# Attention with unscaled probabilities: inverse row sums taken through DRAM, output rows scaled on GpSimd

## What was changed

Probabilities stay unscaled. GpSimd takes one inverse for all nine columns of row sums; TensorE transposes it within the fourth group of transposes, ScalarE copies it out, SyncE stores it to DRAM in `inv1` and loads it again, spread over the partitions of each head, into the room of `wo_raw`. GpSimd multiplies the copied output rows by it ahead of their store. For that room the load of the first output weights stands behind the last scaling. The high parts of q and k are made by GpSimd instead of ScalarE.

```diff
@@ -82,8 +82,8 @@
 TENSOR_ORDER = (("q", "t0", "v0", "v1", "t1"), ("q", "t2"), ("q", "v2", "v3", "t3"),
                 ("q", "t4", "v4", "t5"), ("q", "v5", "v6"), ("t6", "q", "t7"),
                 ("q", "v7", "v8", "t8"), ("q", "t9"), ("q", "t10", "v9"))
-SCALAR_ORDER = (("e", "t0", "h0", "t1"), ("e", "h1", "t2"), ("e", "t3"),
-                ("e", "t4"), ("e", "v0", "t5", "h2", "t6"), ("e", "t7"),
+SCALAR_ORDER = (("e", "t0", "t1"), ("e", "t2"), ("e", "t3"),
+                ("e", "t4"), ("e", "v0", "t5", "t6"), ("e", "t7"),
                 ("e", "t8"), ("e", "t9"), ("e", "t10", "v1"))
 
 
@@ -99,6 +99,7 @@
         x1 = nc.dram_tensor("x1", (PAIRS, P, S), F32, kind="Internal").ap()
         y1 = nc.dram_tensor("y1", (KT, P, NTOK), F32, kind="Internal").ap()
         w_parts = nc.dram_tensor("w_parts", (4 * FU, P, 7 * 2 * 2 * P), F32, kind="Internal").ap()
+        inv1 = nc.dram_tensor("inv1", (PAIRS, TILES, P), F32, kind="Internal").ap()
         r1 = nc.dram_tensor("r1", (CT // P, P), F32, kind="Internal").ap()
         x1_batches = x1.rearrange("(b t) p s -> b p t s", t=KT)
         y1_tokens = y1.rearrange("t p s -> p t s")
@@ -168,6 +169,10 @@
 
         q0_raw = probs[1][:, 0:2 * S].rearrange("p (h s) -> p h s", h=2)
         q0_hi = probs[1][:, 2 * S:4 * S].rearrange("p (h s) -> p h s", h=2).bitcast(F32R)
+
+
+        inv_all = wo_raw[:, :, :].rearrange("p a d -> p (a d)")[:, 0:S]
+        inv_rows = wo_raw[:, :, :].rearrange("p a d -> p (a d)")[0:TILES, S:S + P]
 
 
         T_BANK, PV_BANK = 6, 7
@@ -213,7 +218,10 @@
         s_sum_eps = sem("s_sum_eps")
         s_inv = sem("s_inv")
         s_copy = sem("s_copy")
-        s_norm = sem("s_norm")
+        s_inv_rows = sem("s_inv_rows")
+        s_inv1 = sem("s_inv1")
+        s_inv_all = sem("s_inv_all")
+        s_scaled = sem("s_scaled")
         s_tr = sem("s_tr")
         s_tr_out = sem("s_tr_out")
         s_pv = sem("s_pv")
@@ -449,7 +457,6 @@
 
             load_part(0)
             load_part(1)
-            load_out_rows(0)
 
             def step(s, par, half, at):
                 if has(at, 1):
@@ -476,9 +483,13 @@
                     for i in range(2):
                         sp.wait_ge(s_x1[i], 48 * KT + 1)
                     load_x(0)
+                if has(at, 1):
+                    sp.wait_ge(s_inv_rows, s)
+                    hold(sp)
+                    sp.dma_start(inv1[s - 1], inv_rows).then_inc(s_inv1, 16)
                 if has(at, 2):
                     p = s - 2
-                    sp.wait_ge(s_pv_out, 2 * (s - 1) + 1)
+                    sp.wait_ge(s_scaled, 2 * (s - 1))
                     hold(sp)
                     xp = x_pair[par]
                     dst = x1[p]
@@ -486,6 +497,13 @@
 
                     sp.dma_start(dst[D:P, FULL * P:S], xp[D:P, 0:LEFT]).then_inc(s_x1[par], 16)
                     sp.dma_start(dst[D:P, 0:FULL * P], xp[D:P, LEFT:S]).then_inc(s_x1[par], 16)
+                if has(at, 1):
+                    sp.wait_ge(s_inv1, 16 * s)
+                    hold(sp)
+                    row = inv1[s - 1].rearrange("t p -> (t p)")
+                    for a in range(2):
+                        sp.dma_start(inv_all[a * D:(a + 1) * D, :],
+                                     row[a * S:(a + 1) * S].partition_broadcast(D)).then_inc(s_inv_all, 16)
 
             attention_steps(sp, step)
 
@@ -537,6 +555,8 @@
                     n = CT // P
                     sp.dma_start(out_tokens[:, c * n:(c + 1) * n, :], y).then_inc(s_out, 16)
 
+            sp.wait_ge(s_scaled, 2 * PAIRS)
+            load_out_rows(0)
             for half in range(2):
                 weights_ahead(half)
             for U in range(UNITS):
@@ -598,7 +618,10 @@
             def transposes(s, par, g, at):
 
                 need = FULL if g < 4 else (TL + 1 if g < 6 else TILES)
-                pe.wait_ge(s_norm, TILES * (s - 1) + need)
+                pe.wait_ge(s_mask, TILES * (s - 1) + need + SLOTS)
+                if g == 4:
+                    pe.wait_ge(s_copy, s)
+                    pe.wait_ge(s_inv, s)
                 if at is None or at < PAIRS or g == 0:
                     pe.wait_ge(s_tr_out, GROUPS * (s - 1) + g + 1)
                 elif g == 1:
@@ -618,6 +641,9 @@
                     cols = [tile_at(i) + FULL * P for i in range(FULL)]
                 for i, col in enumerate(cols):
                     tr = pe.transpose(psum[:, t_bank(at, g), i * P:(i + 1) * P], pr[:, col:col + P], ident[:, :])
+                if g == 4:
+                    tr = pe.transpose(psum[0:TILES, t_bank(at, g), P:2 * P],
+                                      row_inv[:, par * TILES:(par + 1) * TILES], ident[:, :])
                 tr.then_inc(s_tr, 1)
 
             def weighted_values(s, par, half, unit, at):
@@ -835,20 +861,6 @@
                 act.activation(x_pair[par][:, c * HALF:(c + 1) * HALF],
                                psum[:, pv_bank(at, c), 0:HALF], ACT.Copy).then_inc(s_pv_out, 1)
 
-            def hi_part(s, par, n):
-
-
-
-                if n == 0:
-                    act.wait_ge(s_q_raw, s * 16 + 16)
-                    act.activation(q_split[:, 0, :], q_raw[:, :], ACT.Identity,
-                                   scale=q_scale[:, 0:1]).then_inc(s_q_hi, 1)
-                else:
-                    if n == 1:
-                        act.wait_ge(s_k_raw, s * 32 + 32)
-                    act.activation(k_stack[par][:, n - 1, 0, :], k_raw[:, n - 1, :],
-                                   ACT.Copy).then_inc(s_k_hi, 1)
-
             def hi_parts_0(head):
 
                 act.wait_ge(s_raw0[head], 64)
@@ -874,6 +886,11 @@
 
                 act.wait_ge(s_tr, GROUPS * (s - 1) + g + 1)
                 n = 1 if g == 4 else FULL
+                if g == 4:
+                    if has(at, 2):
+                        act.wait_ge(s_inv1, 16 * (s - 1))
+                    act.activation(inv_rows, psum[0:TILES, t_bank(at, g), P:2 * P],
+                                   ACT.Copy).then_inc(s_inv_rows, 1)
                 act.activation(tr_dst(par, g),
                                psum[:, t_bank(at, g), 0:n * P].rearrange("p (i n) -> p i n", i=n),
                                ACT.Copy).then_inc(s_tr_out, 1)
@@ -935,8 +952,6 @@
                             copy_blocks(s, 1 - par, n, at)
                         if what == "v" and has(at, 2):
                             copy_output(s, par, half, n, at)
-                        if what == "h" and (at != 0 or n == 0) and has(at, -1):
-                            hi_part(s, 1 - par, n)
                     if at == PAIRS - 1 and t in (2, 3, 4, 5):
                         squares(0, (0, 2, 1, 3)[t - 2])
                     if at in (PAIRS - 1, PAIRS) and t == 2:
@@ -949,8 +964,6 @@
                             input_hi(0, i)
                     if at == 0 and t == 1:
                         hi_parts_0(1)
-                    if at == 0 and t in (4, 5):
-                        hi_part(s, 1 - par, t - 3)
 
 
             def first_copy(U, a):
@@ -1477,51 +1490,60 @@
             pool.wait_ge(s_setup_v, SETUP)
             pool.wait_ge(s_minus_one, 1)
 
-            def split_pair(s, par):
-
-
-                pool.wait_ge(s_q_hi, s + 1)
+            def split_pair(s, par, half, at):
+
+
+                pool.wait_ge(s_q_raw, s * 16 + 16)
+                if at != 0:
+                    pool.wait_ge(s_stack[1 - par], STACKS * (half + 1 - par))
                 hold(pool)
                 pool.tensor_scalar(q_raw[:, :], q_raw[:, :], q_scale[:, 0:1], 1.0,
                                    ALU.mult, ALU.mult).then_inc(s_q_scaled, 1)
                 pool.wait_ge(s_q_scaled, s + 1)
+                hold(pool)
+                pool.tensor_scalar(q_split[:, 0, :], q_raw[:, :], 1.0, 1.0,
+                                   ALU.mult, ALU.mult).then_inc(s_q_hi, 1)
+                pool.wait_ge(s_q_hi, s + 1)
                 pool.tensor_tensor(q_split[:, 1, :], q_raw[:, :], q_split[:, 0, :].bitcast(F32),
                                    ALU.subtract).then_inc(s_q_lo, 1)
-                pool.wait_ge(s_k_hi, 2 * s + 2)
+                pool.wait_ge(s_k_raw, s * 32 + 32)
+                hold(pool)
+                pool.tensor_scalar(k_stack[par][:, :, 0, :], k_raw[:, :, :], 1.0, 1.0,
+                                   ALU.mult, ALU.mult).then_inc(s_k_hi, 1)
+                pool.wait_ge(s_k_hi, s + 1)
                 pool.tensor_tensor(k_stack[par][:, :, 1, :], k_raw[:, :, :],
                                    k_stack[par][:, :, 0, :].bitcast(F32),
                                    ALU.subtract).then_inc(s_k_lo, 1)
 
-            def inverse(s, par, batch):
-
-                a, b = (0, TL + 1) if batch == 0 else (TL + 1, TILES)
-                cols = slice(par * TILES + a, par * TILES + b)
-                pool.wait_ge(s_mask, TILES * s + b + SLOTS)
+            def inverse(s, par):
+
+                cols = slice(par * TILES, (par + 1) * TILES)
```

(48 more changed lines are left out.)

## The program it belongs to

```python
def attention(q, k, v, tau):
    scores = q @ k.T / sqrt(64)
    thresh = max(scores, axis=-1) - tau
    scores = where(scores >= thresh, scores, -1e9)
    attn = exp(scores - max(scores, axis=-1))
    attn = attn / (sum(attn, axis=-1) + 1e-9)
    return attn @ v
def layer(x, w_gate, w_val, w_out):
    g = x @ w_gate
    return (silu(g) * (x @ w_val)) @ w_out
x = tokens_by_heads(attention(q, k, v, tau))
x = x / sqrt(mean(x * x, axis=-1) + 1e-6) * rms_g
return layer(layer(x, wg1, wv1, wo1), wg2, wv2, wo2)
```

## The kernel as it stood

| | before |
|---|---|
| median of three runs | 1222.53 us |
| lowest, highest | 1222.16, 1222.64 us |
| the profiled execution's own time | 1224.25 us |
| its span | 1222.1 us |
| TensorE matmul busy | 1148.4 us (94%) |
| VectorE busy | 786.3 us (64%) |
| ScalarE busy | 555.9 us (45%) |
| GpSimd busy | 245.6 us (20%) |

### One profiled run, no edit

The page is one execution under the profiler, slowest core; times in us unless marked ns, Lnnn a source line. Parts: engine busy times, 40 slices in busy tenths (PEclk is TensorE's granted clock), DMA queues, the critical chain, the costliest instruction groups (busy, mean ns, idle before and its releaser), DMA issues.

```text
span 1222.1 us, 18966 instructions
## 1 busy us (share of the span) xinstructions
PE 1148.4 (94%) x6584; PEld 997.9 (82%) x6584; DVE 786.3 (64%) x1663; ACT 555.9 (45%) x1023; POOL 245.6 (20%) x297
## 2 busy tenths in 40 slices
PE   4899999997869989999999999999999999999997
PEld 3666666665558978999999999889989999899996
DVE  5788788786767767654575446777866545654542
ACT  4787777776545333442233222454334322432222
POOL 4787787785700000000000000000000000000000
PEclk9999999998989999999999999999999999999999
DMA  6444444443176647562737543397666745555431
GB/s 164 90 115 120 107 116 116 106 116 91 31 258 238 236 178 273 233 247 82 288 138 268 217 171 138 120 344 251 226 246 226 259 153 209 179 194 223 152 131 51
DMA packets 79333, 216.92 MB, mean 177 GB/s; under 512 B 27680, under 2 KB 42016, under 8 KB 70048
## 3 DMA queue, kind: packets, MB, share of 16 engines
q1 hardware_dynamic: 79104, 215.71, 52.0%
q10 hardware_dynamic: 160, 0.30, 0.1%
HBM read 148.93 MB, written 58.20 MB: 169 GB/s over the span
## 4 chain that ended last, share of the span: by engine, by line
PE 79%; DVE 7%; ACT 4%; DMA 4%; issue 3%; POOL 2%; SPq 1%; DVEq 0%; POOLq 0%
PE psum L722 13%; PE psum L723 12%; PE psum L724 12%; PE psum L620 7%; PE psum L641 5%; PE psum L591 4%; PE psum L763 4%; PE psum L764 4%; PE psum L761 4%; PE psum L749 4%; PE psum L748 4%; PE psum L747 4%; ACT probs_t L877 3%; DVE h_raw L1242 1%; DMA r<-rstd 1%
## 5 line engine op out<-in xcount | busy, mean ns | idle before, releaser
L722 PE MATMUL psum<-xs,w_ring 128*128 128x384 f32 x1008 | 346.6, 344 | 23.7 <-DVE three_sum L1242 6.0
L723 PE MATMUL psum<-xs,w_ring 128*128 128x384 f32 x1008 | 343.1, 340 | 0.0
L724 PE MATMUL psum<-xs,w_ring 128*128 128x384 f32 x1008 | 341.7, 339 | 0.0
L722 PEld LDWEIGHTS psum<-xs,w_ring 128*128 128x128 f32 x1008 | 190.4, 189 | 47.8 <-DVE silu L1242 11.7
L723 PEld LDWEIGHTS psum<-xs,w_ring 128*128 128x128 f32 x1008 | 190.5, 189 | 8.2
L724 PEld LDWEIGHTS psum<-xs,w_ring 128*128 128x128 f32 x1008 | 190.6, 189 | 0.0
L983 ACT ACTIVATE h_hi<-h_raw 128x384 fp32r<-128x384 f32 x144 | 75.6, 525 | 249.8 <-DVE h_raw L1273 136.3
L1130 DVE TENSOR_REDUCE neg_max<-psum 128x1 f32<-128x576 f32 x144 | 108.6, 754 | 61.7 <-PE psum L591 61.6
L591 PE MATMUL psum<-k_stack,q_stack 128*128 128x288 f32 (+2 forms) x672 | 128.2, 322 | 17.9 <-DVE q_stack L1117 10.1
L972 ACT ACTIVATE silu<-silu 128x384 f32<-128x384 f32 x108 | 56.5, 523 | 171.6 <-DVE silu L1242 171.6
L620 PE MATMUL psum<-ident,probs 128*128 128x128 f32 x656 | 110.2, 290 | 22.4 <-ACT probs_t L877 20.8
(11 more groups left out here) (91 smaller groups left out, 1681.4 us busy)
## 6 DMA issues: line engine op xcount, KB each, us to landing
w_ring<-w_parts SPq DMA_DIRECT2D x48, 1792.0 KB, 7.4
w_parts<-w_ring SPq DMA_DIRECT2D x24, 1792.0 KB, 6.8
wo_raw<-wo SPq DMA_DIRECT2D x36, 512.0 KB, 7.8
k_raw<-kT SPq DMA_DIRECT2D x30, 288.0 KB, 4.5
q_stack<-q_split SPq DMA_DIRECT2D x60, 144.0 KB, 2.5
w_raw<-wg SPq DMA_DIRECT2D x12, 512.0 KB, 7.9
w_raw<-wv SPq DMA_DIRECT2D x12, 512.0 KB, 8.2
y<-stage SPq DMA_DIRECT2D x3, 1536.0 KB, 7.2
```

What stands on the lines that cost most here:

```text
L722: pe.matmul(dst, w_hi, x_hi, start=(fresh and k == 0), stop=False, skip_group_check=True)
L723: pe.matmul(dst, w_hi, x_lo, start=False, stop=False, skip_group_check=True)
L724: mm = pe.matmul(dst, w_lo, x_hi, start=False, stop=(k == 1), skip_group_check=True)
```

## Timing with the edit

Change in run time: +0.82%.

The changed kernel took 1233.94 us (median of five, 1230.03 to 1235.61) beside 1222.64 us before on the same chip (1222.16 to 1224.21): a ratio of 1.0082, 95% interval 1.0059 to 1.0104, so slower. The ratios here are estimated from all runs and differ a little from the quotient of the two medians (1.0092 here). The profiled execution took 1233.94 us, its span is 1231.8 us, 9.7 longer than that of before.

What follows compares the result with a forecast made beforehand. TensorE was taken to bound the attention loop (17.55 of 18.19 us a step). Start -4, loop +2 and end +7 gave about +5, shaded to +4: 1226.5 us, 8 times in 10 between 1218 and 1233.

Steps and rivals of the forecast that it cites:

- The direction, slower: Whole kernel: slower by over 0.2%, chance 0.55; within 0.2%, chance 0.2.
- TensorE sets the loop's pace: Attention loop: TensorE is busy 17.55 of an 18.19 us step, so removing ScalarE and GpSimd work doesn't end its waits.
- the rival by which the freed time closes that idle: Loop: most of TensorE's 0.64 us idle a step closes, some 9 us back, near 1217 us; chance of faster 0.25.
- +2 us over the loop: Loop, fourth group of transposes: one more transpose and a ScalarE copy add 0.1 to 0.2 us a step, about +2 us.
- Shading the sum down: Whole sum: lowered from about +5 to +4 us, since ScalarE's freed time must help somewhere.
- -4 us at the start: Start: about 2.5 us from output weights no longer ahead of the first stacked q, 1.5 from transposes not awaiting GpSimd.
- +7 us at the end: End of attention: later first normalisation, inverses' trip with last multiplications, and output weights ahead of the weight load, together +7 us.
- The first normalisation: End: GpSimd scales pair 13 before the weight parts, delaying this normalisation by about 1.5 us.
- The trip of the inverses and the scaling of the last pair: End: last output rows wait for the inverses' trip through DRAM and two multiplications, near +2.7 us.
- The output weights' issue and their 512 KB: End: issued on SyncE ahead of the weight load, they add about 0.4 us of issue and 2.3 for 512 KB.
- Nothing for the layers behind: Layers after the attention: the sum held only start, loop and end terms, with none for these layers.

## Afterwards

### Why the prediction was right or wrong

The main cause of the slowdown: at the end of the attention the last pairs' scaling on GpSimd, with the spread of their inverses that feeds it, delays the last store of attention rows, and the weights that the first layer waits for stand behind that store in one queue. ScalarE goes on with the third weight part at 361.51 us instead of 353.64. With the scaling of only the last three pairs and the spread of their inverses left out, and the other thirteen pairs and the late output weights kept, the kernel took 1223.32 us, 0.9998 of the time before (0.9988 to 1.0007), against 1.0082 for the whole change. From pair 12's copy (ScalarE's copy of the fourth group of transposes of that pair, a mark in the steady loop that every trace has) to the use of the weight part it then needs 77.5 us, as before (77.9), against 86.8.

- *The direction, slower, and the place, the end of the attention*: right. The forecast was 1226.5 us, 4 above before; measured were 1233.94, 11.3 above its neighbour of 1222.64. That is 0.9 us beyond the upper end of the stated range (1218 to 1233); by the ratio of 1.0082 on the 1222.53 us before it is 1232.6, just inside. Too much for the loop (about 1.3 us) and for the output weights (1.7) hid a part of what the sum lacked elsewhere; that the sum came out nearer than its terms is luck.
- *TensorE sets the loop's pace, so ScalarE's and GpSimd's freed time gives nothing*: right. 1.58 and 3.89 us less busy a step left the step at 18.25 us, from 18.19, and TensorE's idle at 0.65 us, from 0.64; so the rival by which the freed time closes that idle fell. The forecast of +2 us over the loop was too much: the eleven steps from pair 1's copy to pair 12's took 200.7 us, 0.5 more than before, and 200.6 to 200.9 in the four other kernels that scale on GpSimd.
- *Shading the sum down because the freed ScalarE time must help somewhere*: wrong. No stretch shows it.
- *-4 us at the start*: more than the times show. In the profiles of the five kernels that share this start, pair 1's copy comes 1.5 to 4.7 us earlier than in that of before, 1.5 in the changed kernel's, with the first stacked q landing in 7.13 to 9.54 us (9.31 before). But the kernel with this start and the last three pairs unscaled took at most 1.5 us less than before (0.9988 to 1.0007). With 0.7 us more for the loop (0.5 over eleven steps, taken to sixteen), the start is worth some 2 us at most, by this estimate.
- *+7 us at the end*: the term that was mis-sized; it was +8.9 from pair 12's copy to the weight part (86.8 us instead of 77.9). All of what follows is counted from that copy:
  - The first normalisation, which was to be delayed by 1.5 us because GpSimd scales pair 13 before the weight parts, is 3.9 later where GpSimd raises the mean squares to a power (48.6 us instead of 44.7). The reason was right: with GpSimd making the low parts of weight part 0 ahead of the second scaling of pair 13, that power came after 45.7 us, and ScalarE's copy of pair 15's output rows 2.9 us earlier than in the changed kernel.
  - The first load of the layer's input was left out of the sum. It stands in SyncE's queue behind pair 12's scaling and two more loads and is issued 1.9 us later, and ScalarE, which waits for it in order, goes on 2.8 us later. Little of it reaches the end: with the last three pairs unscaled ScalarE is 1.8 us later there too, and pair 15's copy comes after 62.9 us, as before. Whether it has a share in the 1.0 us that the normalisation kept with weight part 0 ahead was not tested.
  - While GpSimd scales pair 14, two of VectorE's subtractions take 2.22 us instead of 1.01: this was not in the sum at all. By pair 15's copy the delay is 5.0 us.
  - The trip of the inverses and the scaling of the last pair, priced at +2.7, are +2.9 (from 5.0 to 7.9), right as a size. But the price left no room for a meeting with VectorE. With weight part 0 moved up, these multiplications, usually 0.8 us each, met VectorE's subtractions, the two took 5.46 us, and the kernel took 1.0060 of the time before; with the two left out besides, 1.0028.
  - The output weights' issue and their 512 KB, priced at +2.7, are +0.7 at the issue and +0.3 at the landing: too much. That load moved alone in the kernel before gave 1.0009 (0.9998 to 1.0020).
- *Nothing for the layers behind*: too little by 1.8 us, the step from +7.9 to +9.7. The windows from 345 to 380 us of before and after (length; busy PE, PEld, DVE, ACT, POOL; granted clock, DMA share, GB/s) show TensorE less busy and at a lower clock:

```profile
345.00:380.00 35.00, 27.59 (x132) 25.42 (x133) 21.33 (x47) 14.15 (x29) 0.00 (x0) 0.86 0.88 317
```

```profile
345.00:380.00 35.00, 22.92 (x94) 21.02 (x95) 21.52 (x44) 13.70 (x26) 1.19 (x2) 0.76 0.78 286
```

  Behind the longer idle stretch TensorE ran longer at the lower of its two levels (1.2 GHz). After 6.0 us of idle before, its matmuls are 0.32 us apart from 354.9 to 358.3 us and 0.17 behind that; after 8.2 us of idle in the changed kernel, they are 0.32 us apart from 362.8 to 368.1. A second such stretch lies in the first chunk, where VectorE waits 7.1 us for the spread scale factors instead of 6.5, and the granted clock is 0.83 from 440 to 460 us after against 0.92 and 0.91 in the two windows from 432 to 452 before. In the profiled executions the kernel before took 868.5 us from the weight part to its end and the changed one 870.3; with the last three pairs unscaled it was 869.3. That the rest is this clock was read from the traces, not tested.

### What to carry to other kernels

Work taken off engines that have slack in the steady loop is worth what the loop's pacing engine gains, here nothing. The price of an added step has to be looked for where the pipeline drains, in the last pairs and the first waits of the next stage, and there above all in the in-order queues: when one early item of a queue is late, every later load is late, and moving a single load ahead can only uncover the next, as it did here. An operation moved to GpSimd has no fixed length: ask what VectorE does at that moment.

### What the runs showed of the hardware

GpSimd's multiplication of two tiles in SBUF takes 0.80 us in the loop, and 4.70 and 4.72 us in two executions where VectorE subtracts tiles that both lie in SBUF; VectorE's pair of subtractions goes from 1.01 to 2.22 us beside it in another place. The Trainium skill, "SBUF — State Buffer", section "SBUF: two separate sides", says that GpSimd and a VectorE instruction with two inputs in SBUF contend for one port pair, which is "an exclusive lock, not a bandwidth split", held by whichever starts first. This agrees with the trace of the 4.70 us: VectorE is in a pair of subtractions from 339.86 to 340.89 us when GpSimd's instruction starts at 340.59, VectorE's next eight go on from 340.80 to 344.64 at their usual length, and GpSimd's ends at 345.29. GpSimd thus waited not for the one VectorE instruction that ran when it started, but for the whole run of subtractions. In the changed kernel GpSimd began 0.35 us behind the start of such a pair, instead of 0.73, and there both engines' instructions grew (1.92 us for GpSimd's two, 1.62 for VectorE's). No run took VectorE's instructions away, so the port as the cause rests on these coincidences, and what decides between the two outcomes stays open.

A second thing: the last of the four 144 KB transfers of the first stacked q, behind the same 1 MB of weights, landed 7.13 to 9.54 us after its issue in six executions, and 9.31 behind 1.5 MB. One profile of each kernel does not tell what those 512 KB are worth.
